# Linear attention in a two-MoE kernel: scores per head in row halves, attend in two blocks, one bank for u and y

## The chip, the cores and the metric

The kernel runs on one core of one Trainium2 chip. Its time is the device time of one execution in microseconds (us); of several executions the median counts. The core has five engines that run at the same time, each through its own list of instructions: TensorE (PE, matrix products; its weight loads are a row of their own, PEld), VectorE (DVE), ScalarE (ACT), GpSimd (POOL) and SyncE (SP, which here issues all DMAs). They wait for each other on semaphores.

## What is computed

Inputs are q, k, v and alpha of 4 batches, 8 heads, 768 tokens and 48 features, and weights of two gated layers.

```
state = alpha[t] * state + outer(k[t], v[t])     # 48 x 48 per head, rows by alpha's feature
y[t]  = q[t] @ state                             # for every token t
x     = y as [3072 tokens, 384]
x     = (sigmoid(x @ w_gate) * (x @ w_val)) @ w_out          # d_ff 1536
out   = max(x @ w1, x @ w2, x @ w3) @ w_out2                 # d_ff 768
```

The recurrence is done in chunks of 128 tokens. With `decay` the running product of alpha inside the chunk and `rdec` its reciprocal, y of a chunk is (q * decay) @ old state, plus the masked scores (q * decay) @ (k * rdec)^T times v. The new state is (old state + (k * rdec)^T v) * decay at the chunk's end.

## The kernel before

Features lie on partitions. The eight heads form four pairs; the even head of a pair sits on partitions 0 to 47, the odd one on 64 to 111 (`HALVES`, `PR` = 112). There are 24 chunks of 128 tokens, six to a batch, and 8 tiles of 384 tokens, three chunks each.

All large products use a split of fp32 into two parts (hi and lo): `product` (L768) makes nine matmuls of 128x128 by 384 into one PSUM bank, `out1` (L790) nine more. Each of the twelve steps f of the first layer (`layer1`, L804) runs gate, val, and out of step f - 1. The second layer (`layer2`) follows once all tiles have passed the first.

The attention of the next tile is woven into layer 1 of this one by a hand-written order. For chunk c of the tile, step f = 3c + 2 has on TensorE: gate; the scores of pairs 0 and 1 (`scores`, half 0) and the transposes of k (`transposes`); val; the scores of pairs 2 and 3 (half 1) and the outer products (`outer`); out. Step f = 3c + 3 has gate, the attend (`attend`), val, out. The three chunks of tile 0 are done in a prologue (L840 to L846), before layer 1 begins; there nothing else runs on TensorE.

`scores` (L727) multiplies k of a pair, 112 rows, by `qz`, which holds the scaled q of the two heads side by side in 256 columns, with zeros on the other head's partitions, so that the product keeps the heads apart. Both halves use the one bank `ps_sc`: DVE has to mask half 0 (`masked`, L557, into `probs`) before TensorE writes half 1. `transposes` (L717) put k of a chunk, token-major, into the bank `ps_u`; ScalarE copies it to SBUF (`khs_copy`), and `outer` (L740) writes k^T v of each pair into the same bank; `new_state` (L567) on DVE reads it. `attend` (L749) goes pair by pair: one product with the state (112 rows by 112 columns, L761), then one with v for each head (128 rows by 48 columns, output on partitions 0 to 47 or 64 to 111, L764). Chunks 0, 6, 12 and 18 start a sequence and have no state product. ScalarE then copies y out of `ps_y` (`y_copy`, L385) into `x_raw` and `y_last`; SP moves the `y_last` rows to their places (`move_last`, L212), and signals `x_final` (`finish_x`).

On POOL `scale_qk` (L320) makes `qz` (two products, L329), the scaled k in two halves (L334, each after its reciprocals), and the scaled q (L335); it waits for the scores of the chunk before, since `qz` is single. In the first tile POOL also splits the weights (`split_w1`, L337). DVE runs `scans` (decay), `recips` (rdec), a small copy into `d_end` (L555), the masks and the new state around h and h_lo of each step (`layer1`, L595). In the prologue DVE and ScalarE also check the range of alpha (`reduce_alpha`, `distance`), whose loads wait for earlier reductions; the last of them decides a branch before layer 1.

## Time and profile before

| | us |
|---|---|
| median of 3 runs | 945.85 (944.78 to 946.29) |
| span of the profiled execution, first to last instruction | 940.9 |
| median less that span | 4.95 |
| TensorE busy | 903.8 (96%) |
| DVE busy | 440.8 (47%) |
| ScalarE busy | 268.4 (29%) |
| POOL busy | 181.9 (19%) |

The profiled execution has no time of its own beside its span; what lies around the span is read from the difference to the median. A row of the timeline reads: start in us, duration in us, engine, line, operation, what it writes and reads, shape, how many neighbours of the same kind were merged into the row. In brackets is the idle time before it and who ended it. Records of TensorE overlap, since a product is in the array while the next begins, so the rate is read from the distance between starts.

### The profile page before, as it was taken

What the parts mean: (1) busy time and instruction counts of PE and PEld (TensorE: products, weight loads), DVE (VectorE), ACT (ScalarE), POOL (GpSimd) and SP (SyncE); (2) the same over time, 40 slices, a digit from 0 to 9 for tenths busy, and PEclk for the clock granted to TensorE, in tenths of its full rate; (3) what the DMA queues carried; (4) which work ended last, traced back from release to release, by engine and by line L of the source; (5) the groups of instructions that cost most, each with busy time, mean ns of one, the idle gap of its engine ahead of it and who ended that gap; (6) DMA issues with size and microseconds to landing.
All of it is one profiled execution on the core that took longest, in us unless ns stands there. A gap on an engine that the chain in (4) does not pass through costs nothing.

```text
span 940.9 us, 14182 instructions
## 1 busy us (share of the span) xinstructions
PE 903.8 (96%) x5345; PEld 862.9 (92%) x5345; DVE 440.8 (47%) x772; ACT 268.4 (29%) x532; POOL 181.9 (19%) x144
## 2 busy tenths in 40 slices
PE   3779999999989999998999999999999999999998
PEld 3569899999979999998999999999999999999997
DVE  7888755555535527535635552222323323323232
ACT  3443332232223223223223223342212222222121
POOL 5456522212202303212212220440000000000000
PEclk9679999999999999999999999999999999999999
DMA  7381021021021010102102102210000000000000
GB/s 281 126 310 50 1 91 42 2 91 42 1 92 42 1 56 35 43 7 85 43 1 91 42 1 75 68 68 1 22 4 25 0 25 25 0 25 25 0 25 25
DMA packets 15615, 46.83 MB, mean 50 GB/s; under 512 B 2128, under 2 KB 6096, under 8 KB 15568
## 3 DMA queue, kind: packets, MB, share of 16 engines
q1 hardware_dynamic: 15568, 46.15, 13.8%
q8 instruction: 36, 0.59, 0.3%
q14 instruction: 11, 0.09, 0.0%
HBM read 40.24 MB, written 4.72 MB: 48 GB/s over the span
## 4 chain that ended last, share of the span: by engine, by line
PE 93%; DVE 3%; issue 2%; ACT 1%; DMA 0%; SPq 0%; ACTq 0%; DVEq 0%
PE ps_val L774 16%; PE ps_gate L774 16%; PE ps_out L799 16%; PE ps_gate L780 8%; PE ps_out L874 8%; PE ps_val L780 8%; PE ps_sc L774 5%; PE ps_sc L736 5%; PE ps_y L764 3%; PE ps_y L761 3%; PE ps_sc L780 3%; PE ps_u L745 2%; PE ps_u L723 1%; DVE rdec L551 1%; DVE decay L542 1%
## 5 line engine op out<-in xcount | busy, mean ns | idle before, releaser
L774 PE MATMUL ps_gate<-x_hi,w_hi 128*128 128x384 f32 x432 | 145.9, 338 | 8.1 <-issue 6.2
L373 ACT ACTIVATE h_hi<-h_sb 128x384 fp32r<-128x384 f32 x144 | 75.6, 525 | 271.2 <-DVE h_sb L612 139.1
L774 PE MATMUL ps_val<-x_hi,w_hi 128*128 128x384 f32 x432 | 149.6, 346 | 0.0
L774 PE MATMUL ps_gate<-x_hi,w_lo 128*128 128x384 f32 x432 | 145.6, 337 | 0.0
L774 PE MATMUL ps_val<-x_hi,w_lo 128*128 128x384 f32 x432 | 145.3, 336 | 0.0
L612 DVE TENSOR_TENSOR h_sb<-act_sb,ps_val 128x384 f32<-128x384 f32 x96 | 52.8, 550 | 186.0 <-PE ps_val L780 185.9
L592 DVE TENSOR_TENSOR h_lo<-h_sb,h_hi 128x384 fp32r<-128x384 f32 x144 | 103.1, 716 | 76.3 <-ACT h_hi L373 76.3
L780 PE MATMUL ps_gate<-x_lo,w_hi 128*128 128x384 f32 x432 | 122.9, 338 | 0.0
L780 PE MATMUL ps_val<-x_lo,w_hi 128*128 128x384 f32 x432 | 121.8, 336 | 0.0
L329 POOL TENSOR_TENSOR qz<-inbuf,decay 48x512 f32<-48x512 f32 x46 | 58.6, 1274 | 296.8 <-DVE decay L542 291.2
L414 ACT ACTIVATE act_sb<-ps_gate 128x384 f32<-128x384 f32 x96 | 47.1, 491 | 193.9 <-PE ps_gate L780 193.7
L774 PEld LDWEIGHTS ps_gate<-x_hi,w_hi 128*128 128x128 f32 x432 | 82.0, 190 | 9.3 <-issue 8.9
L698 DVE TENSOR_TENSOR act_sb<-act_sb,ps_val 128x384 f32<-128x384 f32 x48 | 26.6, 554 | 132.2 <-PE ps_val L780 132.2
L774 PEld LDWEIGHTS ps_val<-x_hi,w_hi 128*128 128x128 f32 x432 | 81.7, 189 | 3.9 <-issue 3.9
L551 DVE RECIPROCAL rdec<-decay 112x128 f32<-112x128 f32 x96 | 83.7, 914 | 0.0
L774 PEld LDWEIGHTS ps_gate<-x_hi,w_lo 128*128 128x128 f32 x432 | 82.0, 190 | 0.0
L774 PEld LDWEIGHTS ps_val<-x_hi,w_lo 128*128 128x128 f32 x432 | 81.8, 189 | 0.0
L780 PEld LDWEIGHTS ps_gate<-x_lo,w_hi 128*128 128x128 f32 x432 | 80.1, 190 | 1.1 <-DVE x_lo L587 0.3
L780 PEld LDWEIGHTS ps_val<-x_lo,w_hi 128*128 128x128 f32 x432 | 79.4, 189 | 0.0
L799 PE MATMUL ps_out<-h_hi,w_hi 128*128 128x384 f32 x288 | 67.1, 340 | 0.0
L736 PE MATMUL ps_sc<-qz,inbuf 112*128 112x256 f32 x184 | 50.4, 398 | 16.2 <-POOL inbuf L334 11.3
L799 PE MATMUL ps_out<-h_hi,w_lo 128*128 128x384 f32 x288 | 65.8, 336 | 0.0
(80 smaller groups left out, 1307.7 us busy)
## 6 DMA issues: line engine op xcount, KB each, us to landing
inbuf<-att_in SPq DMA_DIRECT2D x23, 704.0 KB, 4.6
mid<-w SPq DMA_DIRECT2D x12, 576.0 KB, 9.0
inbuf<-att_in SPq DMA_DIRECT2D x23, 256.0 KB, 3.0
mid<-alpha_flat SPq DMA_DIRECT2D x8, 576.0 KB, 6.8
inbuf<-w SPq DMA_DIRECT2D x6, 768.0 KB, 4.3
out<-x_raw SPq DMA_DIRECT2D x7, 576.0 KB, 3.0
x_raw<-y_last SPq DMA_DIRECT2D x48, 24.0 KB, 1.9
mid<-att_in SPq DMA_DIRECT2D x1, 704.0 KB, 10.0
```

The costliest lines, as they stand in the source:

```text
L329: nc.gpsimd.tensor_tensor(qz[r, :, n, :], att(buf(Cs), Q, r), decay[r, par], ALU.mult).then_inc(qz_done, 1)
L373: return nc.scalar.activation(o, i_, ACT.Copy)
L414: nc.scalar.activation(act_sb[:, :], ps_gate[:, 0:TOK], ACT.Sigmoid).then_inc(sig_done, 1)
L551: nc.vector.reciprocal(rdec[0:PR, Cs % 2, p, :], decay[0:PR, Cs % 2, p, :]).then_inc(rdec_done, 1)
L592: nc.vector.tensor_tensor(h_lo[:, f % 2, :], h_sb[:, :], h_hi[:, f % 2, :].bitcast(F32), ALU.subtract).then_inc(lo_done, 1)
L612: nc.vector.tensor_tensor(h_sb[:, :], act_sb[:, :], ps_val[:, 0:TOK], ALU.mult).then_inc(h_done, 1)
L736: ins = mm(ps_sc[:, n * 2 * CH:(n + 1) * 2 * CH], att(buf(Cs), K)[:, p, :], qz[0:PR, p, :, :].rearrange("p n t -> p (n t)"), start=True, s ...
L761: mm(ps_y[0:PR, p, :], state[0:PR, par, p, :], att(buf(Cs), Q)[:, p, :], start=True, stop=False, skip_group_check=True)
L774: mm(bank, w_at(half, f, c + k * P, total=total), x_hi[:, k, :], start=(k == 0 and half == 0), stop=False)
L780: return mm(bank, w_at(0, f, c + k * P, total=total), x_lo[:, k, :], start=False, stop=(k == KT - 1))
L799: ins = mm(ps_out[:, m, 0:TOK], w_at(wh, f, 2 * DM + m * P), h[:, f % 2, :], start=(f == 0 and n == 0), stop=(f == NF1 - 1 and n == 2))
L874: ins = mm(ps_out[:, m, 0:TOK], h[:, f % 2, m * P:(m + 1) * P], w_at(wh, f, 3 * DM, DM, W2C), start=(f == 0 and n == 0), stop=(f == NF2 - ...
```

## The change

`qz` and its two products go. `scores` is called once a chunk. For each pair it multiplies k of one head (48 rows, partitions 0 to 47 or 64 to 111) by the scaled q of the same head, 128 columns, into a bank for even heads (`ps_sc`) and one for odd heads (`ps_sc_odd`). The call stands before the transposes; nothing of it is left after val. The scores wait for the scaled q, which POOL now makes first. To have a bank for it, `ps_u` goes: u (transposes and outer products) shares the bank of `ps_y`, and in the prologue a bank of `ps_out`. So the transposes also wait until y of the chunk before has been copied out, and the attend until the new state has been made. `attend` issues the four state products first and then the eight value products, and moves from before val to after val. DVE makes both masks before h of f = 3c + 2. ScalarE's y copy moves behind h_hi.

```diff
@@ scale_qk (POOL)
-                if not (isinstance(i, int) and Cs == 0):
-                    pool.wait_ge(sc_done, 2 * C)
-                    pool.wait_ge(qh_done, C)
-                for n, r in enumerate(HALVES):
-                    nc.gpsimd.tensor_tensor(qz[r, :, n, :], att(buf(Cs), Q, r), decay[r, par], ALU.mult).then_inc(qz_done, 1)
-                pool.wait_ge(qz_done, 2 * C + 2)
+                nc.gpsimd.tensor_tensor(att(buf(Cs), Q), att(buf(Cs), Q), decay[0:PR, par], ALU.mult).then_inc(qh_done, 1)
                 for half in range(2):
                     ...
-                nc.gpsimd.tensor_tensor(att(buf(Cs), Q), att(buf(Cs), Q), decay[0:PR, par], ALU.mult).then_inc(qh_done, 1)
@@ new
+        def u_bank(Cs, i):
+            if isinstance(i, int) and Cs < CPT:
+                return ps_out[:, 1, :]
+            return ps_y.rearrange("p a t -> p (a t)")
@@ layer1 (ScalarE)
-                    if att_next and f in (3, 6, 9):
-                        y_copy(CPT * (Ts + 1) + (f - 3) // 3, i)
                     ...
                     copy(h_hi[:, f % 2, :], h_sb[:, :]).then_inc(h_hi_done, 1)
+                    if att_next and f in (3, 6, 9):
+                        y_copy(CPT * (Ts + 1) + (f - 3) // 3, i)
@@ masked, layer1 (DVE)
-                dve.wait_ge(sc_done, 2 * C + half + 1)
+                dve.wait_ge(sc_done, C + 1)
                     ...
                     elif att:
                         masked(*att, 0)
+                        masked(*att, 1)
                     ...
                     elif att and f % 3 == 2:
-                        masked(*att, 1)
                         new_state(*att)
@@ transposes (TensorE)
+                if not (isinstance(i, int) and Cs < CPT):
+                    pe.wait_ge(y_evac, C)
@@ scores
+                pe.wait_ge(qh_done, C + 1)
+                if not (isinstance(i, int) and Cs == 0):
+                    pe.wait_ge(mask_done, 2 * C)
+                for p in range(PAIRS):
+                    if p % 2 == 0:
+                        pe.wait_ge(kh_done, 2 * C + p // 2 + 1)
+                    for r, bank in zip(HALVES, (ps_sc, ps_sc_odd)):
+                        ins = mm(bank[:, p * CH:(p + 1) * CH], att(buf(Cs), K, r)[:, p, :],
+                                 att(buf(Cs), Q, r)[:, p, :], start=True, stop=True)
                 ins.then_inc(sc_done, 1)
@@ attend
+                if isinstance(i, int) and Cs < CPT:
+                    if not first:
+                        pe.wait_ge(state_done, 2 * C)
+                else:
+                    pe.wait_ge(state_done, 2 * C + 2)
                 if not first:
-                    pe.wait_ge(state_done, 2 * C)
+                    for p in range(PAIRS):
+                        mm(ps_y[0:PR, p, :], state[0:PR, par, p, :], att(buf(Cs), Q)[:, p, :],
+                           start=(p == 0), stop=False, skip_group_check=True)
                 for p in range(PAIRS):
-                    if not first:
-                        mm(ps_y[0:PR, p, :], state[0:PR, par, p, :], att(buf(Cs), Q)[:, p, :],
-                           start=True, stop=False, skip_group_check=True)
                     for n, r in enumerate(HALVES):
                         ...
@@ layer1 (TensorE)
                     if att_next and f in (2, 5, 8):
-                        scores(C0 + (f - 2) // 3, i, 0)
+                        scores(C0 + (f - 2) // 3, i)
                         transposes(C0 + (f - 2) // 3, i)
-                    if att_next and f in (3, 6, 9):
-                        attend(C0 + (f - 3) // 3, i)
                     ...
                     product(ps_val[:, 0:TOK], f, DM, W1C).then_inc(val_done, 1)
                     if att_next and f in (2, 5, 8):
-                        scores(C0 + (f - 2) // 3, i, 1)
                         outer(C0 + (f - 2) // 3, i)
+                    if att_next and f in (3, 6, 9):
+                        attend(C0 + (f - 3) // 3, i)
```

## Rows read from the trace of the kernel before

**Rows 1.** The page: busy time (us, share, instructions); chain that ended last, by engine.

```profile
PE 903.8 (96%) x5345; PEld 862.9 (92%) x5345; DVE 440.8 (47%) x772; ACT 268.4 (29%) x532; POOL 181.9 (19%) x144
PE 93%; DVE 3%; issue 2%; ACT 1%; DMA 0%; SPq 0%; ACTq 0%; DVEq 0%
```

**Rows 2.** TensorE's groups by shape: xcount | busy us, mean ns | idle before.

```profile
L736 PE MATMUL ps_sc<-qz,inbuf 112*128 112x256 f32 x184 | 50.4, 398 | 16.2 <-POOL inbuf L334 11.3 <-DVE probs L562 4.4 <-issue 0.4
...
L764 PE MATMUL ps_y<-probs,inbuf 128*48 128x128 f32 x368 | 38.5, 301 | 0.0
L761 PE MATMUL ps_y<-inbuf,state 112*112 112x128 f32 x152 | 35.4, 315 | 0.0
```

**Rows 3.** Timeline, TensorE, scores, transposes and outer products of one chunk in layer 1.

```profile
384.92 1.03 PE L736 MATMUL ps_sc<-qz,inbuf 112*128 112x256 f32 x4
385.79 0.55 PE L723 MATMUL ps_u<-cst,inbuf 112*128 112x112 f32 x4
...
387.76 1.03 PE L736 MATMUL ps_sc<-qz,inbuf 112*128 112x256 f32 x4
388.62 0.94 PE L745 MATMUL ps_u<-inbuf,khs 128*112 128x96 f32 x8
```

**Rows 4.** Timeline, TensorE, attend of the same chunk, and the product behind it.

```profile
392.57 0.38 PE L761 MATMUL ps_y<-inbuf,state 112*112 112x128 f32 x2
392.88 0.43 PE L764 MATMUL ps_y<-probs,inbuf 128*48 128x128 f32 x4
393.23 0.47 PE L761 MATMUL ps_y<-inbuf,state 112*112 112x128 f32 x2
...
395.51 0.45 PE L774 MATMUL ps_val<-x_hi,w_hi 128*128 128x384 f32 x1
```

**Rows 5.** Timeline, TensorE, attend of chunk 12, which starts a sequence.

```profile
299.67 0.51 PE L780 MATMUL ps_gate<-x_lo,w_hi 128*128 128x384 f32 x2
300.11 1.08 PE L764 MATMUL ps_y<-probs,inbuf 128*48 128x128 f32 x16
301.12 0.44 PE L774 MATMUL ps_val<-x_hi,w_hi 128*128 128x384 f32 x1
```

**Rows 6.** Timeline, DVE and TensorE, chunk 7: h, end of the new state, attend.

```profile
161.79 0.56 DVE L612 TENSOR_TENSOR h_sb<-act_sb,ps_val 128x384 f32<-128x384 f32 x1 [1.28 <-PE ps_val L780]
...
165.16 0.35 DVE L583 TENSOR_TENSOR state<-stmp,d_end 48x192 f32<-48x192 f32 x1
...
166.40 0.38 PE L761 MATMUL ps_y<-inbuf,state 112*112 112x128 f32 x2
```

**Rows 7.** Timeline, SP and ScalarE, end of tile 0 in layer 1.

```profile
124.18 0.36 SPq L196 DMA_DIRECT2D inbuf<-att_in  x1
...
128.20 0.53 ACT L373 ACTIVATE x_hi<-x_raw 128x384 fp32r<-128x384 f32 x1 [1.07 <-PE ps_val L780]
```

**Rows 8.** Timeline, POOL and DVE, prologue, chunks 1 and 2.

```profile
17.41 2.60 POOL L329 TENSOR_TENSOR qz<-inbuf,decay 48x512 f32<-48x512 f32 x2 [3.92 <-PE ps_sc L736]
...
22.67 2.61 POOL L341 TENSOR_TENSOR w_lo<-mid,w_hi 128x1152 fp32r<-128x1152 f32 x1
...
20.30 5.01 DVE L555 COPY d_end<-decay 112x4 f32<-112x4 f32 x1
...
25.99 0.43 DVE L534 TENSOR_SCALAR mid<-mid 112x512 f32<-112x512 f32 x1
...
30.77 0.69 DVE L562 TENSOR_TENSOR probs<-ps_sc,cst 128x512 f32<-128x512 f32 x1 [1.37 <-PE ps_sc L736]
```

**Rows 9.** Timeline, ScalarE and TensorE: last y copy of the prologue, first gate product.

```profile
45.45 0.98 ACT L373 ACTIVATE x_raw<-ps_y 48x384 f32<-48x384 f32 x2 [1.87 <-PE ps_y L764]
...
52.00 0.66 PE L774 MATMUL ps_gate<-x_hi,w_hi 128*128 128x384 f32 x1 [1.81 <-ACT x_hi L373]
```

**Rows 10.** Timeline, DVE and TensorE, tile 0, chunk 3: h_lo and second score half.

```profile
64.20 4.01 DVE L592 TENSOR_TENSOR h_lo<-h_sb,h_hi 128x384 fp32r<-128x384 f32 x1 [0.59 <-ACT h_hi L373]
...
68.96 1.10 PE L736 MATMUL ps_sc<-qz,inbuf 112*128 112x256 f32 x4 [1.82 <-DVE probs L562]
```

More of the change, by code:

```diff
@@ L382, in khs_copy @@
                 act.wait_ge(u_done, C)
[L383 removed]
+                copy(khs[:, :], u_bank(Cs, i)[:, 0:PAIRS * PR]).then_inc(khs_done, 1)
             def y_copy(Cs, i):
@@ L437, in general @@
                     act.wait_ge(gen_stored, row * 32 + 32)
-                    for part, bank in ((act_sb, ps_sc), (h_sb, ps_u)):
+                    for part, bank in ((act_sb, ps_sc), (h_sb, ps_sc_odd)):
                         ins = copy(part[0:2, :], bank[0:2, 0:TOK])
@@ L721, in transposes, with scores @@
                     pe.wait_ge(state_done, 2 * C)
+                if not (isinstance(i, int) and Cs < CPT):
+                    pe.wait_ge(y_evac, C)
                 for p in range(PAIRS):
[L723 removed]
+                    ins = nc.tensor.transpose(u_bank(Cs, i)[:, p * PR:(p + 1) * PR], att(buf(Cs), K)[:, p, :],
                                               ident[0:PR, 0:PR])
                 ins.then_inc(tr_done, 1)
[L727 to L737 removed]
+            def scores(Cs, i):
+                C = Cs + 6 * i
+                pe.wait_ge(qh_done, C + 1)
[7 more added lines that the diff above has]
+                                 att(buf(Cs), Q, r)[:, p, :], start=True, stop=True)
                 ins.then_inc(sc_done, 1)
@@ L834, in general @@
                     pe.wait_ge(gen_row, row + 1)
-                    for n, bank in enumerate((ps_sc, ps_u)):
+                    for n, bank in enumerate((ps_sc, ps_sc_odd)):
                         ins = mm(bank[0:2, 0:TOK], heads[0:PR, :], gen[0:PR, 4, n * TOK:(n + 1) * TOK],
@@ L841, in _ @@
             for c in range(CPT):
-                scores(c, 0, 0)
+                scores(c, 0)
                 transposes(c, 0)
-                scores(c, 0, 1)
                 outer(c, 0)
```

32 lines of the change are left out of this document (8 added, 24 removed).

## Prediction

> **What bounds the kernel now.** First the busy shares and the chain that ended last: the reader is to see TensorE busy 96% of the span and 93% of the chain on it, DVE 3% [rows 1]. So an edit is worth what it takes from TensorE's own stream, plus what it takes from the few stretches where TensorE waits. Then the groups of TensorE by shape, for the attention part alone: the scores (L736, 192 records with the mid ones, 24 chunks of 8), the value products (L764, 16 a chunk), the state products (L761, 8 for each of 20 chunks) [rows 2]. Every fp32 product stands there as two records. Then the timeline of one chunk inside layer 1, the view that carries the sum, since there TensorE never idles: what counts is the distance between starts, not a record's own length (a 300 ns record is overlapped by the next). Last the two places where it does idle: the prologue up to 52 us, and one wait in the first token tile.
>
> **How a chunk reads.** 21 of the 24 chunks run inside layer 1. In [rows 3] four score records of 256 columns take 384.92 to 385.79, 0.216 each, and the four of the second half 387.76 to 388.62, again 0.216: 1.73 a chunk. That is 0.108 per 128 columns. In [rows 4] one round of the attend is two state records and four value records, and repeats every 0.758 (the 2.94 from 392.57 to 395.51 are one round of 0.67 and three of 0.758). Two state records are worth 2 x 0.108, yet the values start 0.31 after the first in the first round and 0.40 later. [rows 5] tells why. There a chunk that starts a sequence has value products alone: after the last full product at 299.84 (the second of the pair that starts at 299.67) they begin 0.27 later, not 0.17, so changing from the full array to the 48-column halves costs 0.10; the 16 records then take 1.01 in all, 0.063 each though each streams 128 columns. So products of the two column halves do run side by side, at 0.108 a pair (1.08 less a record's 0.27 over 7.5 pairs), and the way back costs about 0.1 again before the first product (301.12), and that product's record is 0.11 longer than a usual one, 0.44 for 0.33, since its weights could not be loaded ahead.
>
> **Attend in two blocks.** Removed: six changes of shape a chunk, three each way. The new block is 8 state records, 7 x 0.110 plus 0.20 to the first value, 0.97; then the 16 values, 1.01 by [rows 5], exit included. 1.98 for 2.94: 0.95 less. It holds for chunks that have a state, 18 in layer 1: 17.1. The three that start a sequence (6, 12, 18) already have values alone: nothing.
>
> **Scores in two row halves.** Same streamed columns: 8 products, 16 records of 128, where 8 of 256 stood; twice the weight loads, each still 128 columns wide. No row of this kernel shows row halves. Ends: if they overlap as the column halves do, 8 pairs; a pair costs 0.108, or 0.112 if the load of 128 columns is the limit (the outer products, with 112 columns to load and 96 to stream, start about 0.097 apart, (0.94 - 0.27) / 7 in [rows 3]). To it come 0.10 for the change in, 0.11 for the first weights, 0.10 out and 0.11 for the transposes' first weights: 8 x 0.111 + 0.42 = 1.31. If they don't overlap: 16 x 0.112 + 0.42 = 2.21. Against 1.73 that is 0.42 less or 0.48 more. I take the overlap, because the column halves of [rows 5] are the nearest row. 21 x 0.42 = 8.9. The Trainium skill, "TensorE: Matmul & The Clock Gate", part 3 on packing, gives a measured gain of 3.07 times for four row tiles, three quarters of the ideal four. By that figure, as an estimate, a pair would cost 0.14 and the sum would end 5 us higher; no run here shows it yet. With all scores ahead of the transposes the second half is not new work, only moved from before the outer product to before the transposes.
>
> **POOL.** Gone are the two zero-padded products, 2.60 a chunk [rows 8], and one memset; the scaled q, about as long as one of them, now comes first and the scores wait for it. In layer 1 POOL ends them long before (the last scaled k is bound by the reciprocals), so this costs nothing there, and frees 2.6 a chunk for the weight split of the first tile.
>
> **New waits, and what covers them.** Both masks now stand before h of f = 2. DVE idles 1.28 between its one mask and h there, until val is done [rows 6]: a second mask of about 0.6 fits, and as scores and val move together it stays so. The attend needs the new state, done at 165.5 [rows 6]; the attend itself moves behind val, from 166.4 to 167.5 or so: 2 us of cover, more as the second mask no longer stands between. If that cover went, TensorE would stand still in front of the attend, with out of this block and gate of the next behind it, and sigmoid and h behind those. The transposes need y copied out, because u and y share a bank: the y copy follows the attend at once and takes some 1.5 (0.98 of it for its larger part, [rows 9]); before the transposes lie out, a whole block and a gate, 45 records at 0.17, over 7 us of cover. The y copy behind h_hi on ScalarE delays the next sigmoid only if it ends after gate of f + 1, and out and gate (3.1 us) lie between. The last y copy of a tile comes up to 1.5 later (val, 9 records of 0.17, now runs before the attend), and so do six y_last moves, the loads of two chunks behind them on SP's queue, and x_final. Those loads are issued at 124.18, when all moves have landed, and ScalarE splits x only at 128.20 [rows 7]: 4 us of cover, 2.5 left. If it goes, every tile would pay the excess.
>
> **Prologue.** Here all is one chain through DVE, POOL and TensorE, so the waits count. [rows 8]: DVE copies d_end at 20.30 and is held for 5.01, until POOL's row of work ends (the split at 22.67 lasts 2.61, to 25.28). The state update and the scans of chunk 2 (25.99 and after) stand behind it. Without qz, POOL's work for chunk 1 does not wait for the scores (17.41) and then run on without a gap: the first k scaling follows the second reciprocal and ends near 18, the copy comes near 19 to 20 with POOL idle and goes through. Then 0.7 of state products and the split of 2.6 stands before the scans of chunk 2, so some of it is given back: of 6 won at the copy I keep 3.5 at that scan (25.99 before). The second mask of chunk 1 waited 1.37 for the second score half [rows 8], and the attends of chunks 1 and 2 shrink as those of layer 1 do. Ends: 2 (the copy stays held; only TensorE's shorter attends are won) and 8 (all of it). I take 6, the sum of 3.5, 1.4 and about 1 of attend. What ends the prologue is y copy of chunk 2 at 45.45, which waited 1.87 for TensorE, and then a fixed tail to the first gate product at 52.00 [rows 9]; late next is the last alpha load, which waits for a reduction on DVE that moves along with the rest. The Trainium skill, "SBUF — State Buffer", section "Who interferes with whom", says that whichever of DVE and GpSimd starts first holds the pair for its whole instruction. The trace agrees with its 5.01. By that rule the scans of chunk 2 (two SBUF inputs) would be held by the split as I assume.
>
> **The wait in tile 0.** The second score half waits 1.82 for the first mask, which h_lo held up for 4.01 behind POOL's weight splits [rows 10]. That wait goes, since scores no longer wait between halves; next is out of f = 1, which needs that h_lo (68.21), so 1.5.
>
> **Sum.** The profiled span is 940.9: less 17.1, 8.9, 6 and 1.5 is 907.4. The median of the runs lies 4.95 above that span (launch and end, outside the records), so 912.3.
>
> **Rivals.**
> A: The row halves don't overlap. For it: no row shows row halves, and both need a full 128-column load. Against: [rows 5]. Price: 0.48 + 0.42 a chunk, 18.9: 931.2.
> B: The two halves are placed on the full array. Then no change of shape, 16 x 0.108 = 1.73, as before: 912.3 + 8.9 = 921.2. This is "the change doesn't do what it says".
> C: A cover goes: the copy in the prologue stays held (4 less won), or the shared bank of u and y holds the transposes or the attend back by some 0.3 a chunk. 912.3 + 4 to 7: 916 to 920. For it: prologue timing hangs on 0.1 us between copy and POOL. Against: cover of 2 us or more in steady state.
> D, the other side: every change of row half drains the array and hides no weights, as a change of shape does. Place: between the eight score products. Price: 7 changes x 0.20 (0.10 drain, 0.11 load, [rows 5]) on A's 2.21 is 3.6 a chunk, 1.9 over before, 40 in 21 chunks: 912.3 + 8.9 + 40 = 961, 15 slower. It decides once the scores of a chunk cost 1.2 more than today, where 25 us (17.1, 6, 1.5) are used up. Against it: the 16 values of [rows 5] alternate between halves without such a cost. The Trainium skill, "TensorEngine Tiling (Array Packing)", "Key Properties", says a drain belongs to a change of mode and not of tile; rows show only the mode's.
>
> **How the numbers follow.** Forecast 56 in 100, A 15, B 8, C 14, D 7. The forecast's own range is 905 to 919: down by 2 for the prologue at 8 and by 4.6 if the 0.22 a chunk for first weights of the scores and transposes is not paid; up by 4 for the prologue at 2, by 1.5 for tile 0 and by 0.05 a chunk for the shape of the scores. The range for 8 in 10 starts there and must take in B, C and half of A: 905 to 931.5. A measurement of this kernel tells 0.2% from no change, some 1.9 us (the runs shown lie within 1.5). All but D are faster by more than that: 0.93. Of D's 0.07 its full price gives slower, 0.05; with two thirds of the price it ends near no change, 0.02.
>
> **What the profile of the changed kernel would show.** Scores: 16 records of 128 columns, starts in pairs, about 0.9 from first to last, and the transposes about 1.1 after the first score. A shows 1.8, D over 3, B 1.7 with no 0.1 ahead of the first. Attend: one block of 8, one of 16, 1.98 to the product behind it. DVE's d_end copy of chunk 1 near 0.1 to 0.5, not 5. First gate product near 46. No TensorE idle time in front of attend or transposes in layer 1. I am wrong if TensorE waits appear at the attend (state), at f = 0 of a tile (x), or if scores are in A's pattern.

## The result and the profile after

The changed kernel takes 899.15 us (median of 4 runs, 898.26 to 900.34) where the kernel before, run beside it, takes 946.07 (944.78 to 947.64): a ratio of 0.9505, with a 95% interval of 0.949 to 0.952. The forecast was 912.3 with a range from 905.0. The sign and the main mechanism were right, and the time lies 13.2 below the forecast and 5.9 below the range. The profiled execution has a span of 896.5, for 940.9 before: 44.4 us less. The medians lie 46.9 apart; the difference is explained below.

The page of the changed kernel, busy shares and chain, answers [rows 1].

```profile
PE 869.1 (97%) x5537; PEld 846.6 (94%) x5537; DVE 420.2 (47%) x772; ACT 268.4 (30%) x532; POOL 120.5 (13%) x95
...
PE 93%; DVE 4%; issue 1%; ACT 1%; DMA 0%; POOL 0%; SPq 0%; ACTq 0%; DVEq 0%; POOLq 0%
```

TensorE is still the bound. It lost 34.7 us of busy time, not 44.4: the other 9.7 were idle. "issue" fell from 2% of the chain to 1%; this is the entry that the prediction passed over.

Timeline of TensorE, one chunk of layer 1 in the changed kernel (start, length, then the group). It answers [rows 3].

```profile
353.52 0.37 PE L736 MATMUL ps_sc<-inbuf 48*128 48x128 f32 x1
353.52 0.37 PE L736 MATMUL ps_sc_odd<-inbuf 48*128 48x128 f32 x1
353.73 0.27 PE L736 MATMUL ps_sc<-inbuf 48*128 48x128 f32 x1
353.74 0.27 PE L736 MATMUL ps_sc_odd<-inbuf 48*128 48x128 f32 x1
353.84 0.27 PE L736 MATMUL ps_sc<-inbuf 48*128 48x128 f32 x1
...
354.61 0.60 PE L722 MATMUL ps_y<-cst,inbuf 112*128 112x112 f32 x4
354.98 0.42 PE L777 MATMUL ps_val<-x_hi,w_hi 128*128 128x384 f32 x1
```

The even and the odd head start together, and a pair follows every 0.11. From the first score to the first transpose 1.09 us pass, and 0.37 more to the product behind the transposes. The attend of the chunk before it, in the same stretch, answers [rows 4]:

```profile
343.52 1.04 PE L763 MATMUL ps_y<-inbuf,state 112*112 112x128 f32 x8
344.48 1.08 PE L767 MATMUL ps_y<-probs,inbuf 128*48 128x128 f32 x16
345.50 0.79 PE L802 MATMUL ps_out<-h_hi,w_hi 128*128 128x384 f32 x3
```

0.96 for the state block and 1.02 for the values, 1.98 to the next product, where the four rounds of [rows 4] took 2.94. The values of [rows 5] needed 1.01.

Timeline of VectorE, prologue of the changed kernel, for the DVE rows of [rows 8]: chunk 1's copy of d_end, the clamp of chunk 2 behind it, its scans, the masks of chunk 1.

```profile
18.92 0.10 DVE L552 COPY d_end<-decay 112x4 f32<-112x4 f32 x1
18.93 0.73 DVE L574 TENSOR_TENSOR state<-ps_out,d_end 48x192 f32<-48x192 f32 x2
19.69 2.98 DVE L531 TENSOR_SCALAR mid<-mid 112x512 f32<-112x512 f32 x1
22.70 1.37 DVE L539 TENSOR_TENSOR_SCAN decay<-mid,zero 112x128 f32<-112x128 f32 x4
24.11 0.69 DVE L559 TENSOR_TENSOR probs<-ps_sc,cst 128x512 f32<-128x512 f32 x1
...
25.57 0.63 DVE L559 TENSOR_TENSOR probs<-ps_sc_odd,cst 128x512 f32<-128x512 f32 x1
```

The copy is no longer held (0.10, not 5.01). The clamp behind it now meets the split of the weights (GpSimd, 19.76 to 22.38) and takes 2.98, where it took 0.43 at 25.99. What reaches the chain is that the clamp ends at 22.67 and not at 26.42. The last y copies and the first gate product answer [rows 9]:

```profile
36.84 0.98 ACT L370 ACTIVATE x_raw<-ps_y 48x384 f32<-48x384 f32 x2 [0.23 <-PE ps_y L767]
```

```profile
41.20 0.27 PE L849 MATMUL ps_gate<-cst,amax 128*1 128x128 f32 x1 [4.42 <-DVE amax L667]
43.28 0.66 PE L777 MATMUL ps_gate<-x_hi,w_hi 128*128 128x384 f32 x1 [1.81 <-ACT x_hi L370]
```

The first gate product comes at 43.28 for 52.00: 8.7 us. The distance from the y copy to it is 6.44 for 6.55, the fixed tail of the prediction.

In tile 0, h_lo still takes 2.78 (at 54.95, 4.01 in [rows 10]) but no score waits for a mask any more. Here are the waits of TensorE over the whole span (line waited for: us in total, times, longest). First before, then after; the first row of each is the kernel's start.

```profile
PE ps_sc L736 <- POOL inbuf L334: 11.3, 1, 11.3
PE ps_gate L774 <- issue: 6.2, 2, 3.3
PE ps_sc L736 <- DVE probs L562: 4.4, 3, 1.8
PE ps_gate L848 <- DVE amax L670: 4.4, 1, 4.4
PE ps_u L723 <- DVE state L577: 4.1, 1, 4.1
PE ps_gate L774 <- ACT x_hi L373: 1.8, 1, 1.8
```

```profile
PE ps_sc L736 <- POOL inbuf L334: 10.8, 3, 10.2
PE ps_gate L849 <- DVE amax L667: 4.4, 1, 4.4
PE ps_gate L777 <- ACT x_hi L370: 3.4, 3, 1.8
PE ps_out L745 <- ACT khs L370: 2.3, 3, 1.1
PE ps_y L763 <- DVE probs L559: 1.8, 1, 1.8
```

The last of these, 1.8 for the probabilities, is the attend of chunk 1 in the prologue, at 26.25. In layer 1 the attend waits once for the state, 0.18 at 64.22, and never for the probabilities.

The row that the prediction has nothing on is the second of before: two waits of a gate product for "issue", 6.2 us, gone after the change. Its place in the kernel before, and the branch of TensorE's loop over pairs of tiles (ns, smallest/middle/largest, and from when to when):

```profile
279.82 0.68 PE L774 MATMUL ps_gate<-x_hi,w_hi 128*128 128x384 f32 x1 [3.30 <-issue]
```

```profile
L857 PEldq COMPARE_BRANCH  x3: 83/5837/6198, 273.4 to 575.2; - x3
```

And both after the change:

```profile
254.75 0.44 PE L777 MATMUL ps_gate<-x_hi,w_hi 128*128 128x384 f32 x1 [0.87 <-ACT x_hi L370]
```

```profile
L858 PEldq COMPARE_BRANCH  x3: 76/3667/3758, 250.7 to 530.7; - x3
```

TensorE jumps back twice, to tiles 3 and 5. It takes 6.2 and 5.8 us before and 3.8 and 3.7 after, while the products already queued go on; what is left over is TensorE standing still. The 0.87 above is put down to x_hi, but that split ends at 254.29 and the branch at 254.46. In every run with the jump, the gate product begins 0.2 to 0.3 after the end of the branch. So what is left after the change is still the jump.

**Where 44.4 us went**, each by distances between starts in both timelines:

| part | predicted | found | from |
|---|---|---|---|
| attend, 18 chunks | 17.1 | 17.3 | 2.94 to 1.98 a chunk |
| scores, 21 chunks | 8.9 | 10.1 | 0.48 a chunk |
| prologue | 6 | 8.7 | first gate product 52.00 to 43.28 |
| tile 0 | 1.5 | 1.9 | wait for the mask gone, 0.3 of it in a less cold gate and val |
| two loop jumps | none | 6.0 | gaps 3.64 and 3.28 to 1.20 and 1.11, and 1.4 of a gate group at half clock |
| left over | | 0.4 | |

The rest of the miss lies outside the span: 4.95 was added to the span and 1.8 is right. Each run here has its own span, and time less span is 1.8 in all of them (898.26 less 896.5; a run of the kernel before: 950.21 less 948.4). So the profiled execution of before was one of about 942.7, a quick one, and 3.1 of the 4.95 were the difference between executions. That of after lies 0.9 below its median (899.15 less 896.5 is 2.65). So 4.95 less 2.65, 2.3 of the 13.2, says nothing of the change: it is which execution happened to be profiled.

### The profile page after: what moved, and what is told of

Same layout as the page of the kernel before. It is cut to its first block, busy times and chain, and to the rows that moved or that the text cites. A ratio compares the mean times of both kernels' runs of the same rounds, so it can differ in the third digit from the quotient of the medians.

```text
span 896.5 us, 14370 instructions
## 1 busy us (share of the span) xinstructions
PE 869.1 (97%) x5537; PEld 846.6 (94%) x5537; DVE 420.2 (47%) x772; ACT 268.4 (30%) x532; POOL 120.5 (13%) x95
## 4 chain that ended last, share of the span: by engine, by line
PE 93%; DVE 4%; issue 1%; ACT 1%; DMA 0%; POOL 0%; SPq 0%; ACTq 0%; DVEq 0%; POOLq 0%
PE ps_out L802 17%; PE ps_gate L777 16%; PE ps_val L777 16%; PE ps_out L875 8%; PE ps_gate L783 8%; PE ps_val L783 8%; PE ps_sc L777 6%; PE ps_sc L783 3%; PE ps_sc L736 3%; PE ps_y L767 3%; PE ps_y L763 2%; PE ps_y L745 2%; PE ps_y L722 1%; DVE amax L636 1%; DVE rdec L548 1%
## 5 line engine op out<-in xcount | busy, mean ns | idle before, releaser
L777 PE MATMUL ps_val<-x_hi,w_hi 128*128 128x384 f32 x432 | 146.9, 340 | 0.0
L589 DVE TENSOR_TENSOR h_lo<-h_sb,h_hi 128x384 fp32r<-128x384 f32 x144 | 87.3, 606 | 76.3 <-ACT h_hi L370 76.3
L330 POOL TENSOR_TENSOR inbuf<-inbuf,decay 112x512 f32<-112x512 f32 x23 | 29.4, 1279 | 320.9 <-DVE decay L539 286.5
L802 PE MATMUL ps_out<-h_hi,w_hi 128*128 128x384 f32 x288 | 69.5, 349 | 0.0
L802 PE MATMUL ps_out<-h_lo,w_hi 128*128 128x384 f32 x288 | 65.3, 334 | 0.0
```

Of the source, the lines that this page charges most:

```text
L330: nc.gpsimd.tensor_tensor(att(buf(Cs), Q), att(buf(Cs), Q), decay[0:PR, par], ALU.mult).then_inc(qh_done, 1)
L589: nc.vector.tensor_tensor(h_lo[:, f % 2, :], h_sb[:, :], h_hi[:, f % 2, :].bitcast(F32), ALU.subtract).then_inc(lo_done, 1)
L777: mm(bank, w_at(half, f, c + k * P, total=total), x_hi[:, k, :], start=(k == 0 and half == 0), stop=False)
L802: ins = mm(ps_out[:, m, 0:TOK], w_at(wh, f, 2 * DM + m * P), h[:, f % 2, :], start=(f == 0 and n == 0), stop=(f == NF1 - 1 and n == 2))
```

## The experiments

Times are medians, ratios are to the kernel before on the same chip. Those of one group ran on one chip. The kernel before took 943.92 in the first group, 945.9 in the second and 944.62 in the third, and 946.07 beside the changed kernel. So a difference to the 899.15 of the changed kernel is uncertain by some 2 us; its ratio is 0.9505.

### First group: one part at a time

**Attend in two blocks alone**, in the kernel before:

```diff
-                for p in range(PAIRS):
-                    if not first:
-                        mm(ps_y[0:PR, p, :], state..., start=True, stop=False)
+                if not first:
+                    for p in range(PAIRS):
+                        mm(ps_y[0:PR, p, :], state..., start=(p == 0), stop=False)
+                for p in range(PAIRS):
                     for n, r in enumerate(HALVES):
-                        ins = mm(ps_y[r, p, :], ..., start=first, stop=True)
+                        ins = mm(ps_y[r, p, :], ..., start=(first and p == 0), stop=True)
```

> The kernel before with one edit: the attend issues its state products first and its value products after, in the old place ahead of val. The step of the prediction on the attend: 0.95 to 0.97 less for each of 18 chunks in layer 1, about 17.3, plus 2 to 3 in the prologue's chunks 1 and 2, so 19 to 20 faster; st to first value 0.97, values 1.01. A rival has the gain of the change come from the scores and the prologue, with the attend's changes of shape only moved: then under 10. The wait at the loop's jump stays near 3 (3.30 and 2.94 before), since neither the loads nor the code before it move.

928.3 us, ratio 0.9831 (0.98 to 0.9862): 15.6 less. A chunk in layer 1 behaves as it should (8 and 16 records, 0.96 less). The prologue does not: first gate product at 52.90 against 52.00, although each attend there is shorter too. And the branch is as slow as before or slower (6458 and 6137 ns). So this part brings its term and no more. 15.6 is less than the 17.3, and in the profiled run the jumps are one reason: the stalls are 3.56 and 3.24 for 3.30 and 2.94, and behind each of them some products are 0.320 apart, behind both and not only the first. The prologue shows why shorter attends did not help there. The attend of chunk 1 ended near 34.2 and TensorE then stood until 36.72 for the scores of chunk 2 (a wait of 2.49).

**Chunk loads behind the jump**, in the kernel before: SyncE waits for the splits of the next tile's x, and then issues the loads.

```diff
                 for Ts in (1, 2):
+                    if Ts == 1:
+                        T = Ts + 2 * i
+                        sp.wait_ge(x_hi_done, CPT * (T + 1))
                     for c in range(CPT):
                         load_chunk(CPT * (Ts + 1) + c, i)
```

> The kernel before with one added wait: at the top of the loop, SP issues the loads of the next chunks only after the x splits of the tile that ends. It asks why TensorE's jump back took 6.20 and 5.84 in the kernel before and 3.76 and 3.67 in the changed one. Theory load: in the kernel before 1.9 MB of chunk loads were issued in the 2 us ahead of the jump (271.25 and 423.05), and the code that the jump needs comes behind them; in the changed kernel they are issued after the jump has begun. Then here the jump takes 3.7 and TensorE's idle time ahead of the first gate falls from 3.3 to about 1, 4 to 6 faster in all with the clock kept up. Theory place: the code lies otherwise in memory, and the loads have nothing to do with it. Then the jump still takes about 6 and the time stays. DVE's scans may start 1 to 2 later in either case, without a wait of TensorE.

939.79 us, ratio 0.9946 (0.9919 to 0.9972), 4.1 less. The "issue" wait of the gate product is gone from the waits, and the branch shows:

```profile
L860 PEldq COMPARE_BRANCH  x3: 83/3297/3398, 274.5 to 570.1; - x3
```

Nothing was changed on TensorE. The same jump of the same loop is 2.5 to 2.8 us shorter when the four loads (1.9 MB) come after it: 278.38 for the first, not 271.25. In both kernels the records of the DMA engines hold a queue of its own, named "instruction", with two packets (0.03 MB) in this stretch. Of the 6.7 us that the two stalls and the cold gate group cost, 1.4 came back as a wait of a value product for h, in tile 1 (136.72), where the late loads also hold and there is no jump to gain from.

**No jump**, in the kernel before: the loop over pairs of tiles is written out on all five engines.

```diff
-            with pe.Fori(0, (TILES - 2) // 2) as i:
+            for i in range((TILES - 2) // 2):
```

> The kernel before with the loop over pairs of tiles written out on all engines, so that there is no jump between tiles of layer 1. What the two jumps cost in the kernel before is taken away: 3.3 and 2.9 of idle time and 1.4 of products at half clock behind the first, so 7.5 faster, 938 to 939. If the code of the written out loop comes late as well, waits of TensorE for nothing the profile shows appear elsewhere in layer 1, and less is won.

936.57 us, ratio 0.9913 (0.9889 to 0.9938): 7.4 less, as expected. Both stalls and the cold gate group are gone. That is the whole price of the two jumps in the kernel before.

**The attend early, in the changed kernel**: ahead of the value products of the same block, as in the kernel before.

```diff
                     if att_next and f in (2, 5, 8):
                         transposes(C0 + (f - 2) // 3, i)
+                    if att_next and f in (3, 6, 9):
+                        attend(C0 + (f - 3) // 3, i)
...
-                    if att_next and f in (3, 6, 9):
-                        attend(C0 + (f - 3) // 3, i)
```

> The changed kernel with the attend moved back ahead of val; all else as changed. Theory load: the y copies, the y_last moves and then the chunk loads come about 1.5 earlier, ahead of TensorE's jump again, whose duration goes back from 3.7 to 5.5 to 6, with 2 more idle at each of the two jumps and perhaps 1.4 of half clock: 4 to 6 slower than the changed kernel. Theory place: the jump stays at 3.7 and the time within 1. The new state is done about 1 ahead of the attend then, so no wait there, or a few tenths a chunk.

905.95 us, ratio 0.9586 (0.9562 to 0.961), 6.8 above the changed kernel (7.7 by the ratios). The branch did not move (3704 and 3667 ns): SyncE's loads wait for the y copy, and that still stands behind h_hi, so they go out at 260.20, after the branch began (258.97). The edit did not bring about what it was meant to test. What it shows is the price of the old place:

```profile
PE ps_y L763 <- DVE state L580: 4.7, 3, 1.8
PE ps_gate L849 <- DVE amax L667: 4.4, 1, 4.4
PE ps_y L763 <- DVE probs L559: 3.3, 1, 3.3
```

The attend now waits for the new state three times in tile 0 (1.79, 1.46 and 1.46, for 0.18 behind val). GpSimd's splits of the weights in that stretch are the likely reason why VectorE is late. Of the 8.2 us that this span is longer (904.7 for 896.5), 4.5 are these waits. About 1.5 more are products at the lower clock behind the first of them (granted 0.56 from 67 to 70; the value products of that attend take 1.87). The other 2.3 are a later first gate product (45.54), in a prologue that the edit does not touch. The wait of 3.3 for the probabilities lies in that prologue and costs nothing: the attend of chunk 1 begins at 26.31, for 26.25.

So the place behind val is worth 4.5 to 6 us in the changed kernel (with the old order, below, the same three waits come to 4.7 and the clock did not fall behind them). It is no gain over the kernel before: there the attend needs only the old state. The wait comes from the bank shared by u and y, and the move hides it.

### Second group: parts taken out of the changed kernel

**Attend interleaved again**, behind val: the loops of the changed kernel put back to four rounds of one state product and two value products (the first diff, the other way round).

> The changed kernel with the attend's products in the old order, state and values pair by pair, but still behind val. What is left is the gain of all else. By the profile of the changed kernel a chunk's attend goes from 1.98 back to 2.94 in 18 chunks: 17.3 slower than the changed kernel, 916.5, if the terms add. If the two blocks had bought something elsewhere too, more than that. The jump keeps its 3.7, since the y copies still come behind h_hi.

920.93 us, ratio 0.9737 (0.9715 to 0.9758), 4.4 above what was expected. A chunk of layer 1 costs 2.94 again, 17.3 in all. The excess lies in the prologue: first gate product at 48.63, 5.4 later than 43.28. The attends of chunks 1 and 2 took 5.2 and about 5 us (a round 1.30, against 0.758 in layer 1), where they took 3.9 and 2.1 in the changed kernel. In the kernel before the two blocks did nothing for the prologue, because there the chain waited for the held copy; with the copy free, TensorE's attend is part of it. How much of the 5.4 is the order and how much the rate of the products, which also differs between profiles of one prologue (below), is not separated.

**Four even heads first, then the four odd ones**: the same products in another order.

```diff
-                for p in range(PAIRS):
-                    if p % 2 == 0:
-                        pe.wait_ge(kh_done, 2 * C + p // 2 + 1)
-                    for r, bank in zip(HALVES, (ps_sc, ps_sc_odd)):
+                pe.wait_ge(kh_done, 2 * C + 2)
+                for r, bank in zip(HALVES, (ps_sc, ps_sc_odd)):
+                    for p in range(PAIRS):
```

> The changed kernel with the scores of all four even heads first and then of all four odd heads; every product, bank and count as before. Theory order: the row halves overlap only because neighbours in the stream alternate between them; then here they run one after the other, 16 starts 0.112 apart and about 2.0 from the first score to the transposes instead of 1.09: 0.9 a chunk, 19 slower in 21 chunks. Rival: the two banks, or the short products alone, give the rate, and the order is free: still 1.09 and no slower.

914.85 us, ratio 0.9682 (0.9657 to 0.9707): 15.7 above the changed kernel. Timeline of TensorE, one chunk in layer 1 of it:

```profile
203.13 0.82 PE L735 MATMUL ps_sc<-inbuf 48*128 48x128 f32 x5
203.68 0.37 PE L735 MATMUL ps_sc_odd<-inbuf 48*128 48x128 f32 x1
203.79 0.27 PE L735 MATMUL ps_sc<-inbuf 48*128 48x128 f32 x1
203.90 0.27 PE L735 MATMUL ps_sc_odd<-inbuf 48*128 48x128 f32 x1
...
204.12 0.72 PE L735 MATMUL ps_sc_odd<-inbuf 48*128 48x128 f32 x5
204.77 0.60 PE L722 MATMUL ps_y<-cst,inbuf 112*128 112x112 f32 x4
```

1.64 from the first score to the transposes, for 1.09. Four even records run alone (0.11 between starts), the next four have three odd ones beside them, and five odd ones run alone: 13 steps in place of 8, neither side by side throughout nor one after the other (16). So products of the two row halves overlap where they stand next to each other in the queue, and some way across a block. It costs 0.55 a chunk, 11.5 in 21; most of the rest is a prologue that ends at 48.67.

**GpSimd's two products put back**, into a buffer that nobody reads, without their wait for the scores:

```diff
+                for n, r in enumerate(HALVES):
+                    nc.gpsimd.tensor_tensor(qz[r, :, n, :], att(buf(Cs), Q, r), decay[r, par], ALU.mult)
                 nc.gpsimd.tensor_tensor(att(buf(Cs), Q), att(buf(Cs), Q), decay[0:PR, par], ALU.mult)
```

> The changed kernel with POOL's two zero-padded products put back ahead of the scaled q, into a buffer that nobody reads: 2.6 of POOL a chunk again, without any wait for scores. It asks where the 8.7 of the prologue came from. Theory POOL: POOL's time is what held the chain, with the d_end copy behind it; then the copy of chunk 1 is held again for some 3, the first gate product goes from 43.3 to 46 to 48, and the first tile waits at its attends: 4 to 6 slower. Theory exchange: it came from scores that no longer wait for a mask between halves; then the first gate is at most 2 later, for the 2.6 ahead of chunk 0's scores.

902.91 us, ratio 0.9548 (0.9526 to 0.957): 3.8 above the changed kernel. The first gate product comes at 47.59, 4.3 later. The work taken from GpSimd is thus a part of the prologue's gain, but not in the way of the prediction: the copy of d_end still takes 0.10, since GpSimd starts chunk 1 at 14.56 and waits for the reciprocals between its products. The chain is later by about 1.9 from the end of chunk 0 on (the copy at 20.77 for 18.92), and the rest is TensorE at half clock from 35 to 50 us (granted 0.50). Two profiles of the unchanged prologue show that lower clock as well (45.54 and 46.02), so only the 1.9 is traced to GpSimd.

**Idle products before the first gate product** of the changed kernel, ten ahead of the transpose of amax and four behind it:

```diff
+            for _ in range(10):
+                mm(ps_val[:, 0:2 * P], ident, cst[:, 0:2 * P], start=True, stop=True)
             pe.wait_ge(flag_step, 1)
             nc.tensor.transpose(ps_gate[0:1, 0:P], amax[:, NA:NA + 1], ident)
+            for _ in range(4):
+                mm(ps_val[:, 0:2 * P], ident, cst[:, 0:2 * P], start=True, stop=True)
```

> The changed kernel plus 14 idle products of 128x256 in fp32 (their results are not read) on TensorE: ten while it waits for the alpha check, four behind that check's transpose. The first gate and val of layer 1 came at starts 0.320 apart after 4.7 and 1.8 of idle time, against 0.173 in the rest, 2.5 in sum for 17 products. If the idle time is why the granted clock was at its lower level there, the spacing is 0.173 from the first product on and the kernel is 2 to 2.6 faster; if the branch or the first use of the weights is why, the spacing stays 0.320. If the products last longer than the wait, the check comes later and part is lost.

901.38 us, ratio 0.9539 (0.9509 to 0.9569): no gain. The first gate and value products start 0.173 apart in place of 0.320 (granted clock 1.00 from 40 to 50, for 0.68 and 0.64): with TensorE busy ahead of them the clock stayed at the full level. The time was lost again at once: the group of f = 0 waits for x_lo (0.9) and for h (1.9), the second gate group takes 3.64 with it. And behind that wait the products are 0.320 apart after all, from 52.7 to about 55.3 (granted 0.50), so the slow stretch was moved and not removed. The scores of chunk 3 come at 58.27, for 55.27. Behind TensorE's cold start stands tile 0's chain: the waits are for VectorE's x_lo and h.

### Third group: the jump and the prologue again

**The old order, in the changed kernel**: attend ahead of the value products, as above, and also the y copy ahead of h_hi.

```diff
+                    if att_next and f in (3, 6, 9):
+                        y_copy(CPT * (Ts + 1) + (f - 3) // 3, i)
                     if f == NF1 - 1:
                         act.wait_ge(val_done, g + 1)
...
                     copy(h_hi[:, f % 2, :], h_sb[:, :]).then_inc(h_hi_done, 1)
-                    if att_next and f in (3, 6, 9):
-                        y_copy(CPT * (Ts + 1) + (f - 3) // 3, i)
```

> The changed kernel with the attend products ahead of the value products again and the copy of y to SBUF ahead of the h_hi copy, both as in the kernel before; row halves and the two blocks stay. Load theory of the jump (SyncE waits for the copy of y before it issues the four loads of the next chunk, and with the old order they go out 1 to 2 us ahead of TensorE's jump): branches take 5.8 to 6.2 us in place of 3.7, the two gaps at the jumps grow to 3 us and more with a cold gate group behind the first, so 5 to 6 us more than with the attend ahead of the value products alone (905.95): about 911.5. Rival (the jump is shorter after the change because the loop's body holds other instructions or fewer): branches stay at 3.7 and the time stays at 906, plus at most 1 us.

914.5 us, ratio 0.9672 (0.9635 to 0.971), 8.6 above the attend alone (8.1 by the ratios). The branch, the loads on SyncE just ahead of it (it begins at 258.04), and the gate product behind it:

```profile
L858 PEldq COMPARE_BRANCH  x3: 76/5704/7601, 258.0 to 548.2; - x3
```

```profile
255.97 0.34 SPq L201 DMA_DIRECT2D inbuf<-att_in  x1
256.50 0.44 SPq L202 DMA_DIRECT2D inbuf<-att_in  x1
257.14 0.33 SPq L201 DMA_DIRECT2D inbuf<-att_in  x1
257.66 0.33 SPq L202 DMA_DIRECT2D inbuf<-att_in  x1
```

```profile
265.92 0.68 PE L777 MATMUL ps_gate<-x_hi,w_hi 128*128 128x384 f32 x1 [4.70 <-issue]
```

The loads go out from 2.1 us ahead of the jump, as in the kernel before, and no longer from 1.2 behind it. The stall is back, larger than it was there. The loop's body on TensorE is the same as in the kernel with only the attend early. With the late loads this is the same test from both sides: what decides the jump is whether the four loads are under way when it is made. One run lies between. With the idle products the first load went out 0.5 ahead of the jump (252.96, and 393.20 at the second) and the other three after it had begun; the jumps took 4.05 and 4.07.

**No jump, in the changed kernel**: the edit of the third experiment.

> The changed kernel with the loop over pairs of tiles written out on all five engines, so that TensorE has no jump between tiles 2 and 3 and tiles 4 and 5. Jump theory (the jump itself still costs the changed kernel its two gaps of 1.204 and 1.110 us between groups against about 0.25 at a border without a jump): 897.3 us, 1.8 below the changed kernel's 899.15, and branches with no time of their own. Rival (longer straight code costs as much in instruction fetch as the jump does, or the gap is a wait on the splits of x, which stays): 899 or above. Beside it the prologue is that of the changed kernel unchanged, so its first gate product shows how much of 43.28 varies from run to run: 43.3 to 45.5 as in the two kernels with the same prologue so far.

896.87 us (896.75 to 897.43), ratio 0.9492 (0.9459 to 0.9524), 2.3 below the changed kernel, but 1.2 by the ratios, whose intervals overlap: the times alone don't show a gain. The trace does show it at the two borders, where there is no wait (three groups of 1.56 in a row), in place of the gaps of 1.20 and 1.11. No product waits for x_hi there either. Its prologue is the changed kernel's own, and ends at 43.51.

**GpSimd held by the scores again**, without its two products:

```diff
+                if not (isinstance(i, int) and Cs == 0):
+                    pool.wait_ge(sc_done, C)
                 nc.gpsimd.tensor_tensor(att(buf(Cs), Q), att(buf(Cs), Q), decay[0:PR, par], ALU.mult)
```

> The changed kernel, with GpSimd made to wait for the score products of the chunk before ahead of its scaling of q, as in the kernel before, but without its two extra products. Dependency theory (what the prologue gained is that GpSimd no longer waits for TensorE, so the chain of chunk 1 no longer meets the split of the weights): the first gate product comes at 48 to 51 us instead of 43.28 and the kernel takes 904 to 906 us. Work theory (it was the time of the two products on GpSimd): the first gate product stays within 43.3 to 45.5 us and the kernel at 899 to 901 us.

900.11 us, ratio 0.9528 (0.9495 to 0.956). First gate product 44.51, 1.2 later; q of chunk 1 at 13.50, the copy of d_end not held. The wait alone costs little, because all scores of a chunk now come before its transposes and so end 4 us earlier than the second half of [rows 8] did, which GpSimd waited for up to 17.41.

**TensorE kept busy, in the kernel before**, in its long wait in chunk 1:

```diff
                 scores(c, 0, 0)
+                if c == 1:
+                    for _ in range(10):
+                        mm(ps_val[:, 0:2 * P], ident, cst[:, 0:2 * P], start=True, stop=True)
                 transposes(c, 0)
```

> The kernel before, with ten idle fp32 products of 256 columns on TensorE in the wait between the first scores and the transposes of chunk 1 (20.9 to 26.1 us), so that its clock does not fall there. Clock theory (a good part of the prologue's gain of 8.7 us was the clock: at the lower level chunk 1 from its transposes on takes about 11 us on TensorE, at the higher one 5.5): granted clock at full level from 25 us on, first gate product at 48 to 49 us, the kernel 3 to 4 us faster than before (942). Rival (VectorE and GpSimd set the prologue's pace and TensorE at either clock waits for them): first gate product within 51.0 to 52.9 us as in the four runs of this prologue, the kernel within 1 us of before.

945.75 us, ratio 1.001 (0.9992 to 1.0028): no difference in the time. The table by stage shows that the clock was there (us, busy of PE, PEld, DVE, ACT, POOL, then the granted clock, DMA share and GB/s):

```profile
25.00:30.00 5.00, 3.00 (x19) 2.43 (x18) 4.45 (x11) 2.65 (x3) 0.33 (x1) 1.00 0.67 234
30.00:35.00 5.00, 3.83 (x32) 2.37 (x31) 4.79 (x8) 1.21 (x3) 3.26 (x3) 1.00 0.02 5
```

and in the kernel before, same stretches:

```profile
25.00:30.00 5.00, 2.29 (x7) 1.82 (x8) 4.28 (x10) 2.65 (x3) 0.28 (x1) 0.50 0.68 233
```

The second scores of chunk 1 still begin at 28.73 (28.69 before), and the first gate product at 50.68, just under the 51.0 to 52.9 of the four profiles of this prologue and not at 48 to 49. The clock in chunk 1 was not without effect: the scores of chunk 2 begin at 34.88, for 36.5 to 37.1 in the four. But chunk 2 ran in part at the lower clock then (granted 0.79 from 35 to 40). So full clock in chunk 1 alone brings 1.6 to 2.2 us there and most of it does not reach the first gate product; full clock through the whole prologue was not tried. The profiled execution also lost more at the jumps (7.7 us of stalls for 6.2), so its time says little of 1 or 2 us.

## Why the prediction missed

**What bounds the kernel, and the attend: right.** A chunk's attend was to take 1.98 and takes 1.98. Counting changes of shape, and reading their cost from a chunk that happens to have only one kind, gave the largest term within 0.2 of 17.3. Undone in the changed kernel it costs the same 17.3.

**Scores: mechanism right, size a little low.** Forecast 1.31 a chunk, rivals A 2.21 and D over 3. The trace shows pairs at 0.112 between starts, as one of the two values given, and 0.10 of entry ahead of the first score, as taken (the gate group there takes 1.66 and not 1.56). With 1.09 to the transposes and 0.06 more on them (0.37 for 0.315) that is 1.25 in the place of 1.31: the load of the transposes' weights costs 0.05 and not 0.11. A, B and D fell. What the Trainium skill says in "TensorEngine Tiling (Array Packing)", "Key Properties", that a drain belongs to a change of mode and not of tile, the trace bears out, with at most 0.01 between the starts of an even and an odd head. The order of the experiment above, 1.64, shows that overlap needs neighbours of different halves.

**Prologue: direction right, size low, cause only half right.** The step that failed is the sum "3.5, 1.4 and about 1". The copy went through, as said, and the clamp behind it was held, as said, and the scan of chunk 2 came 3.75 earlier, near the 3.5. The other two terms, "1.4 and about 1", were worth 5 and not 2.4. The attends and scores of chunks 1 and 2 count for more than their lengths in layer 1, since TensorE runs part of them at half the rate; that each delay also moves VectorE's next step is the likely rest. With GpSimd's two products back 4.3 are lost, with the attend interleaved 5.4, and with the wait alone 1.2: the shares overlap and don't add up. Of one prologue five profiles gave 43.3, 43.5, 43.5 (with the idle products), 45.5 and 46.0. The late two have TensorE at half clock in chunk 2 (8 state products in 1.87, 1.06 in the changed kernel). So 2 us of it is not settled by the edit; why the clock fell in those two and not in the others stays open.

The granted clock does not tell the rate in this stretch. In the changed kernel the attend of chunk 1 takes 3.86, for 1.98 in layer 1, with a granted clock of 1.00:

```profile
25.00:30.00 5.00, 3.75 (x24) 3.23 (x24) 4.87 (x9) 0.00 (x0) 1.20 (x2) 1.00 0.39 160
```

The distance between starts does tell it.

**Tile 0: right.** 1.5 forecast, 1.9 found, and 0.18 of waiting for the state was left.

**The moved attend was costed at nothing, and that held.** [rows 6] gave 2 us of cover behind val. Here it held in tile 0 as well, down to 0.18 us; the old place would have cost 4.5 there in waiting for the state, and in one run 1.5 more of lower clock. The cover of the x splits held. The prediction's own sign of being wrong, a wait at f = 0 for x, does stand in the list of waits (0.87 and 0.77), but it is the end of the jump, as shown above.

**The jumps: not in the prediction at all.** The step that failed is the one on the last y copy and the loads behind it ("4 us of cover, 2.5 left"), which put their moving later at nothing. It was worth 6.0 us, and this is the term that put the time outside the range. The y copy was said to move six y_last moves and two chunk loads behind it; priced was only who waits for their data. It was not asked what else these transfers meet. In the kernel before they were issued from 271.25, and TensorE's jump began at 273.35. The wait "issue" of 6.2 us stood in the list of TensorE's waits all the time. Had it been priced as a possible gain, between 0 and these 6.2, the range's lower end would have been 899 or so. The Trainium skill, "Runtime: NRT & Kernel Launch", section "Instruction fetch mechanics", says that a taken branch out of the window already fetched must bring the target's instructions in by DMA before it goes on. The runs agree with it and add the part that mattered here: 3.3 to 4.0 us when no chunk load was issued ahead of it, 5.7 to 7.6 with all four ahead. That the fetch stands in line behind the loads' packets is the likely reading; no record shows one waiting.

**Outside the span: 2.3 us.** "Launch and end" was taken as 4.95 from one profiled execution and the median of others. It is 1.8, and the other 0.85 of the 2.65 is the profiled execution of the changed kernel, which was faster than the median.

Together: 10.9 of span (6.0 jumps, 2.7 prologue, 1.2 scores, 0.2 attend, 0.4 tile 0, 0.4 not assigned) and 2.3 outside are the 13.2.

## What to carry to other kernels

On an engine that is never idle in steady state, group products by the part of the array they use: each change of shape cost 0.1 in and 0.1 to 0.2 out here, six of them less a chunk were worth 0.96, and products on different halves have to be neighbours to overlap. When a change moves transfers, look at everything that shares the DMA engines at that time; here that was most likely the fetch of instructions at a loop's jump. A stall that a profile calls "issue" is a cost with a cause, and belongs in the range. Compare a profiled span with the time of its own run, not with the median of others.

## What the hardware showed unexpectedly

- A jump back of TensorE took 3.3 to 4.0 us with no bulk load issued ahead of it, 4.1 with one of them 0.5 us ahead, and 5.7 to 7.6 with four (1.9 MB) issued in the 2 us before it. Written out, the kernel before is 7.4 us faster.
- Behind a 3.3 us stall at the jump the clock was granted at half, 1.2 GHz of 2.4, for nine products (0.320 between starts for 0.173, 1.4 us in all); behind one of 2.9 us it was not. The length of the stall does not sort the cases: behind 3.56 and 3.24 (attend in two blocks alone) and behind 2.80 (old order) the first products were at the full rate and the clock fell only after three to seven of them.
- In the prologue products ran at half the rate under a granted clock of 1.00 (the attend of chunk 1: 3.86 for 1.98).
- Even heads then odd heads: 1.64 a chunk, alternating: 1.09. The two halves overlapped across the border of the blocks, by three or four of eight records.
- The clamp on VectorE, a 112 x 512 instruction of 0.43 us, took 2.98 beside a weight split of 2.62 on GpSimd.
